# Last tile of a retention and two-layer kernel: roots and turns of single blocks, a new order of stores, and block moves on two queues

## The diff under test

The last two blocks of the last tile (5,2) and (5,3) get a root, a reciprocal and a turn each on their own, ahead of the work for the blocks (4,3) and later; `scale_out` moves between the two halves of `ln_high` of the next block. The 16 transfers that move the last tile are split: SyncE issues f = 0 and 1 for each i, GpSimd f = 2 and 3. SyncE issues its two for i = 0 before the store of block (4,2) and the other six after it. In the stage of tile 0 one `x2_low` on VectorE changes places with `take_up(1, 3)`.

```diff
--- before.py
+++ after.py
@@ -334,6 +334,7 @@
         normalized = sem("normalized")
         z_ready = sem("z_ready")
         ln_t_moved = [sem(f"ln_t_moved{i}") for i in range(PARTS)]
+        ln_t_high_moved = [sem(f"ln_t_high_moved{i}") for i in range(PARTS)]
         std_ready = sem("std_ready")
         rstd_ready = sem("rstd_ready")
         y2_done = sem("y2_done")
@@ -681,12 +682,12 @@
             for s in range(4):
                 sp.wait_ge(x2_stored[s], DMA * 2 * B)
 
-            def move_turned(t):
-
-                for i in range(PARTS):
+            def move_turned(t, parts=range(PARTS)):
+
+                for i in parts:
                     sp.wait_ge(z_ready, BLOCKS * t)
                     sp.wait_ge(ln_lo_ready, 2 * (BLOCKS * (t - 1) + i + 1))
-                    for f in range(PARTS):
+                    for f in range(PARTS if t + 1 < C_TILES else PARTS // 2):
                         sp.dma_start(ln_t[32 * f:32 * f + 32, i, :, :],
                                      z_of(t)[32 * i:32 * i + 32, :, f, :, :].rearrange("p k j c -> p k (j c)")).then_inc(
                                          ln_t_moved[i], DMA)
@@ -715,10 +716,12 @@
                 store_out(t - 1, 3)
                 for j in range(3):
                     if (t, j) == (C_TILES - 2, 2):
-                        move_turned(t + 1)
+                        move_turned(t + 1, (0,))
                     store_out(t, j)
                 if t + 2 < C_TILES:
                     move_turned(t + 1)
+                elif t + 1 < C_TILES:
+                    move_turned(t + 1, (1, 2, 3))
 
             tiles(stage_c)
             store_out(C_TILES - 1, 3)
@@ -826,6 +829,14 @@
                     store_x2(t, 2 + q, 0, q, c21_copied, q)
                 for q in range(2):
                     store_x2(t, q, 1, 2 + q, c12_copied, q)
+
+            for i in range(PARTS):
+                pool.wait_ge(z_ready, BLOCKS * (C_TILES - 1))
+                pool.wait_ge(ln_lo_ready, 2 * (BLOCKS * (C_TILES - 2) + i + 1))
+                for f in range(PARTS // 2, PARTS):
+                    pool.dma_start(ln_t[32 * f:32 * f + 32, i, :, :],
+                                   z_of(C_TILES - 1)[32 * i:32 * i + 32, :, f, :, :].rearrange("p k j c -> p k (j c)")).then_inc(
+                                       ln_t_high_moved[i], DMA)
 
 
         @block.tensor
@@ -1290,8 +1301,11 @@
                 n = t * BLOCKS + j
                 if t == 0:
                     act.wait_ge(turned, n * 2 + g + 1)
+                elif t + 1 < C_TILES:
+                    act.wait_ge(ln_t_moved[j], DMA * PARTS * t)
                 else:
-                    act.wait_ge(ln_t_moved[j], DMA * PARTS * t)
+                    act.wait_ge(ln_t_moved[j], DMA * (PARTS * (t - 1) + PARTS // 2))
+                    act.wait_ge(ln_t_high_moved[j], DMA * (PARTS // 2))
                 at_least(act, y2_done, n * 2 + g - 3)
                 act.activation(ln_t_hi[:, j % 2, 4 * g:4 * g + 4, :].rearrange("p k n -> p (k n)"), ln_source(t, j, g),
                                ACT.Copy).then_inc(ln_hi_ready, 1)
@@ -1320,6 +1334,13 @@
                 n, pair = (t - 1) * BLOCKS + 2 * q, slice(2 * q, 2 * q + 2)
                 act.wait_ge(d_squared, n + 2)
                 act.activation(std[:, pair], squares_sum[:, pair], ACT.Sqrt,
+                               bias=eps_col[:], scale=1.0 / F2).then_inc(pair_std_ready, 1)
+
+            def deviation_of_one(j):
+
+                t, one = C_TILES - 1, slice(j, j + 1)
+                act.wait_ge(d_squared, (t - 1) * BLOCKS + j + 1)
+                act.activation(std[:, one], squares_sum[:, one], ACT.Sqrt,
                                bias=eps_col[:], scale=1.0 / F2).then_inc(pair_std_ready, 1)
 
             def scale_out(t, j):
@@ -1425,27 +1446,38 @@
                     exponent(2, 1)
                     return
                 for j in range(BLOCKS):
+                    if not run_up_of(t, j):
+                        tail(t, j)
+                        continue
                     if j > 0:
                         scale_out(t, j - 1)
                     elif t > 1:
                         scale_out(t - 1, 3)
-                    if run_up_of(t, j):
-                        both_high(t, j)
-                    elif (t, j) != (C_TILES - 1, 3):
+                    both_high(t, j)
+                    last_up = (t + 1, j + 1) if j < 3 else (t + 2, 0)
+                    square_solu(*last_up)
+                    if j % 2 == 0:
+                        deviation_of_pair(t + 1, j // 2)
+                    copy_h(*run_up_of(t, j), 0)
+                    if run_up_of(t, j) == LAST_BLOCK:
                         both_high(*next_block(t, j))
-                    last_up = (t + 1, j + 1) if j < 3 else (t + 2, 0)
-                    if last_up[0] < C_TILES:
-                        square_solu(*last_up)
-                        if j % 2 == 0:
-                            deviation_of_pair(t + 1, j // 2)
-                    if run_up_of(t, j):
-                        copy_h(*run_up_of(t, j), 0)
-                        if run_up_of(t, j) == LAST_BLOCK:
-                            both_high(*next_block(t, j))
-                        if j % 2 == 1 and t + 2 < C_TILES:
-                            x2_high(t + 2, j // 2)
-                        copy_h(*run_up_of(t, j), 1)
-                        exponent(*run_up_of(t, j))
+                    if j % 2 == 1 and t + 2 < C_TILES:
+                        x2_high(t + 2, j // 2)
+                    copy_h(*run_up_of(t, j), 1)
+                    exponent(*run_up_of(t, j))
+
+            def tail(t, j):
+
+                if (t, j) == (C_TILES - 2, 2):
+                    deviation_of_one(2)
+                    square_solu(*LAST_BLOCK)
+                    deviation_of_one(3)
+                if (t, j) == LAST_BLOCK:
+                    scale_out(t, j - 1)
+                    return
+                ln_high(*next_block(t, j), 0)
+                scale_out(*((t, j - 1) if j else (t - 1, 3)))
+                ln_high(*next_block(t, j), 1)
 
             tiles(stage_c)
             scale_out(C_TILES - 1, 3)
@@ -1732,7 +1764,7 @@
 
             def normalize(t, j):
 
-                dve.wait_ge(pair_rstd_ready, 2 * (t - 1) + j // 2 + 1)
+                dve.wait_ge(pair_rstd_ready, 2 * (t - 1) + (j if (t, j) == LAST_BLOCK else j // 2 + 1))
                 dve.tensor_scalar(solu[:, j % 2, :], solu[:, j % 2, :], mean[:, j:j + 1], rstd[:, j:j + 1], ALU.add,
                                   ALU.mult).then_inc(normalized, 1)
 
@@ -1760,6 +1792,12 @@
 
                 dve.wait_ge(pair_std_ready, 2 * (t - 1) + q + 1)
                 dve.reciprocal(rstd[:, 2 * q:2 * q + 2], std[:, 2 * q:2 * q + 2]).then_inc(pair_rstd_ready, 1)
+
+            def invert_one(j):
+
+                n = 2 * (C_TILES - 2) + j
+                dve.wait_ge(pair_std_ready, n)
+                dve.reciprocal(rstd[:, j:j + 1], std[:, j:j + 1]).then_inc(pair_rstd_ready, 1)
 
             for u in range(PRODUCTS - UNITS, PRODUCTS):
                 down_low(u)
@@ -1831,8 +1869,8 @@
                     row_max(1, 3)
                     both_low(0, 3)
                     turn_up(1, 1)
+                    take_up(1, 3)
                     x2_low(2, 1)
-                    take_up(1, 3)
                     row_max(2, 0)
                     invert_pair(1, 1)
                     turn_up(1, 2)
@@ -1843,24 +1881,24 @@
                     take_up(2, 1)
                     return
                 for j in range(BLOCKS):
-                    if run_up_of(t, j):
-                        both_low(t, j)
-                    elif (t, j) != LAST_BLOCK:
+                    if not run_up_of(t, j):
+                        if (t, j) == (C_TILES - 2, 2):
+                            for k in (2, 3):
+                                invert_one(k)
+                                turn_up(t + 1, k)
+                        if (t, j) != LAST_BLOCK:
+                            both_low(*next_block(t, j))
+                        continue
+                    both_low(t, j)
+                    if j % 2 == 0:
+                        invert_pair(t + 1, j // 2)
+                    turn_up(t + 1, j)
+                    row_max(*run_up_of(t, j))
+                    if run_up_of(t, j) == LAST_BLOCK:
                         both_low(*next_block(t, j))
-                    if t + 1 < C_TILES:
-                        if j % 2 == 0:
-                            invert_pair(t + 1, j // 2)
-                        if (t + 1, j) != LAST_BLOCK:
-                            turn_up(t + 1, j)
-                        if (t + 1, j + 1) == LAST_BLOCK:
-                            turn_up(*LAST_BLOCK)
-                    if run_up_of(t, j):
-                        row_max(*run_up_of(t, j))
-                        if run_up_of(t, j) == LAST_BLOCK:
-                            both_low(*next_block(t, j))
```

(6 more changed lines are left out.)

## The program it belongs to

```python
def _moe2_ref(x, w_in, w_out, g_ln):          # x: 3072 x 512, w_in: 512 x 1024, w_out: 1024 x 512
    h = x @ w_in
    h_max = np.max(h, axis=-1, keepdims=True)
    e = np.exp(h - h_max)
    sm = e / (np.sum(e, axis=-1, keepdims=True) + 1e-09)
    solu = h * sm
    mu = np.mean(solu, axis=-1, keepdims=True)
    var = np.mean((solu - mu) ** 2, axis=-1, keepdims=True)
    ln = (solu - mu) / np.sqrt(var + 1e-06) * g_ln
    return (ln @ w_out).astype(np.float32)
```

## Where the time went without the edit

| | before |
|---|---|
| time, median of three | 978.58 us |
| the profiled execution: time / span | 977.8 / 976.0 us |
| TensorE busy | 942.0 us (97%) |
| VectorE / ScalarE / GpSimd busy | 643.0 / 521.4 / 136.2 us |
| two `down2` blocks without a gap, 928.60 to 934.06 and 934.06 to 939.52 | 5.46 us each |
| the first two `down2` blocks of the last tile, 943.57 to 956.33 | 12.76 us |
| the other two, 957.84 to 969.00 | 11.16 us |
| from the last matmul to the end of the span | 7.0 us |
| one root on ScalarE (L1322) / normalize (L1736) / turn (L1746) on VectorE | 0.30 / 0.81 / 1.25 us |
| one half block `ln_high` (L1296) / `ln_low` (L1751) | 0.62 / 0.69 us |
| granted TensorE clock, mean of the core | 0.992 |

### One profiled run, no edit

One profiled execution on the slowest core, in us unless ns is written; L12 is line 12 of the kernel. 1 busy time (PEld: TensorE's weight loads), 2 busy tenths in 40 slices (PEclk: granted clock), 3 DMA queues, 4 the chain that ended last, 5 costly groups with the idle time before them and its releaser, 6 DMA issues.

```text
span 976.0 us, 14650 instructions
## 1 busy us (share of the span) xinstructions
PE 942.0 (97%) x5334; PEld 832.4 (85%) x5334; DVE 643.0 (66%) x1064; ACT 521.4 (53%) x910; POOL 136.2 (14%) x170
## 2 busy tenths in 40 slices
PE   7979999999999999999999999999999999999986
PEld 4656787887899999999999999999888788888865
DVE  3777886776778654544678877678465776666631
ACT  3654654555465442433546555555677776666631
POOL 4314401101115510000062101010000000000000
PEclk9999999999999999999999999999999999999999
DMA  9747636536153513131453726430511245161442
GB/s 259 225 151 216 184 135 192 162 142 190 46 188 114 185 59 114 65 114 49 165 207 130 243 91 206 141 119 30 197 33 44 49 113 136 37 155 37 102 97 64
DMA packets 103847, 126.61 MB, mean 130 GB/s; under 512 B 8160, under 2 KB 84320, under 8 KB 103776
## 3 DMA queue, kind: packets, MB, share of 16 engines
q1 hardware_dynamic: 98320, 109.28, 36.5%
q0 software_dynamic: 4736, 15.73, 4.7%
q10 hardware_dynamic: 720, 0.66, 0.3%
HBM read 77.41 MB, written 37.75 MB: 118 GB/s over the span
## 4 chain that ended last, share of the span: by engine, by line
PE 78%; DVE 8%; issue 4%; DMA 3%; ACT 3%; SPq 2%; POOL 2%; DVEq 0%; ACTq 0%; POOLq 0%
PE psum L947 10%; PE psum L950 10%; PE psum L949 10%; PE psum L385 8%; PE psum L386 7%; PE psum L387 7%; PE psum L983 6%; PE psum L986 6%; PE psum L985 6%; PE psum L840 3%; PE psum L874 2%; PE psum L864 2%; PE psum L853 2%; DMA w_raw<-weights 1%; SPq L690 1%
## 5 line engine op out<-in xcount | busy, mean ns | idle before, releaser
L947 PE MATMUL psum<-xo_hi,w_hi 128*128 128x384 f32 x560 | 194.5, 347 | 6.0 <-DVE xo_lo L1620 2.1
L950 PE MATMUL psum<-xo_hi,w_lo 128*128 128x384 f32 x560 | 187.9, 336 | 0.0
L949 PE MATMUL psum<-xo_lo,w_hi 128*128 128x384 f32 x560 | 187.8, 335 | 0.0
L947 PEld LDWEIGHTS psum<-xo_hi,w_hi 128*128 128x128 f32 x560 | 105.5, 188 | 12.5 <-DVE xo_lo L1620 3.4
L949 PEld LDWEIGHTS psum<-xo_lo,w_hi 128*128 128x128 f32 x560 | 105.6, 189 | 0.6
L950 PEld LDWEIGHTS psum<-xo_hi,w_lo 128*128 128x128 f32 x560 | 105.4, 188 | 0.0
L1161 ACT ACTIVATE xo_hi<-b 128x768 fp32r<-128x768 f32 x84 | 70.6, 846 | 63.6 <-PE psum L986 51.9
L1514 DVE TENSOR_TENSOR xo_lo<-b,xo_hi 128x768 fp32r<-128x768 f32 x84 | 80.1, 955 | 34.1 <-ACT xo_hi L1161 33.9
L385 PE MATMUL psum<-w_out_hi,ln_t_hi 128*128 128x512 f32 x192 | 75.7, 394 | 7.1 <-DVE ln_t_lo L1751 7.1
L1634 DVE TENSOR_TENSOR psum<-psum,p_buf 128x384 f32<-128x384 f32 x48 | 27.1, 565 | 75.2 <-PE psum L950 75.2
L385 PE MATMUL psum<-w_in_hi,x_hi 128*128 128x512 f32 x192 | 75.3, 392 | 0.2
(11 more groups left out here) (139 smaller groups left out, 2024.4 us busy)
## 6 DMA issues: line engine op xcount, KB each, us to landing
act_dram<-act_buf SPq DMA_DIRECT2D x48, 384.0 KB, 2.4
b<-act_dram SPq DMA_DIRECT2D x48, 384.0 KB, 4.7
ln_t<-z SPq DMA_DIRECT2D x80, 128.0 KB, 3.0
kq_buf<-k_t SPq DMA_DIRECT2D x32, 192.0 KB, 2.7
kq_buf<-q_t SPq DMA_DIRECT2D x64, 96.0 KB, 3.0
q_dec<-q_t SPq DMA_DIRECT2D x32, 192.0 KB, 2.5
w_raw<-weights POOLq DMA_DIRECT2D x12, 512.0 KB, 4.4
x_dram<-x_tile SPq DMA_DIRECT2D x4, 1536.0 KB, 6.0
```

Of the source, the lines that this page charges most:

```text
L947: pe.matmul(dst, hi[:, cols], xo_hi[:, i, kc, :], start=i in (P1, P7) and kc == 0, stop=False, skip_group_check=True)
L949: pe.matmul(dst, hi[:, cols], xo_lo[:, i, kc, :], start=False, stop=False, skip_group_check=True)
L950: mm = pe.matmul(dst, lo[:, cols], xo_hi[:, i, kc, :], start=False, stop=kc == HK - 1, skip_group_check=True)
```

## A guess before measuring

TensorE was taken to bound the kernel up to 939.52, then the last tile's moves. Waits and lower clock, 4.05 + 1.84 + 1.51 less about 0.6, gave 6.8 us off: 971.8 us, range 969.8 to 976.0.

## Timing with the edit

The kernel needs nearly the same time, 0.37% less.

The changed kernel takes 975.43 us (median of 20 runs, 972.80 to 977.54); the kernel before, run beside it, takes 979.12 us. The ratio is 0.9963, 95% interval 0.9954 to 0.9972: 3.7 us less, where 6.8 were forecast. 971.8 us was predicted, and the time lies inside the range of 969.8 to 976.0, but the gain is little more than half of the forecast one: 0.37%, in the band within 0.5% that had a chance of 0.18, where 0.77 stood on faster by over 0.5%.

What follows compares the result with a forecast made beforehand.

Steps and rivals of the forecast that it cites:

- The moves start 4.5 us earlier: Last tile's moves: table load and first root fit before 928.3, so moves start at about 932.9 instead of 937.39.
- On two queues the issue halves, and the first part is there 4.6 to 5.6 us after the start: Last tile's transfers: issues shared by SyncE (0.69 us each) and GpSimd (0.72) bring the first part at 937.5 to 938.5.
- TensorE's first wait shrinks from 4.05 to between 0 and 1 us, and the clock stays up: Last tile's first block: the gap gets too short for the clock to fall, which had cost 1.84 us.
- The store of (4,2), no longer behind sixteen moves, frees the third block: Last tile: that store is issued near 939, so TensorE's 1.51 us wait before the third block goes.
- The sum: Last tile: 4.05 + 1.84 + 1.51 us, less about 0.6 left over, makes a gain of 6.8 us.
- The strongest way to the other side: Last tile: GpSimd's 512-byte pieces go slowly, first part no earlier, second opens 2 us gap: 980.5 us; slower by over 0.5%: 0.05.

## Afterwards

### Why the prediction was wrong

The main cause of the outcome: the early moves were spread over two queues that share the same DMA engines, so the part that TensorE waits for came no faster than a part that nobody needed yet. The first part, the four transfers that the first block of the last tile needs, took 8.27 us from issue to use where it had taken 4.77 us, and that ate 3.5 of the 4.7 us by which the moves started earlier. Its last transfer, on SyncE's queue, landed 7.55 us after its issue, while GpSimd's queue carried 0.73 MB, only 0.26 MB of it for the first part. Two kernels that differ by the queue alone, both with SyncE's moves all ahead of the store of block (4,2), show the cost. With two queues the first part took 8.16 us and TensorE waited 2.73 us for it; with all moves in order on SyncE's queue it took 6.28 us and TensorE waited 0.84 us. The stretch from the last exponential to the end fell from 47.70 to 46.43 us by it, though a new wait of 1.92 us for a store's buffer took part of the gain. A second cost came on top: SyncE's moves of the later parts, held behind that store, cost 1.76 us of the end.

Point by point:

- **The moves start 4.5 us earlier.** Right: 4.7 us. The table load and the first root fit ahead of the last block's mean, and the second root needs no second load. A table load lasts 1.28 us in every trace here. The Trainium skill, *ScalarE: Activation LUTs*, section *What ACT_TABLE_LOAD costs*, gives about 1283 ns, which agrees; the root followed directly behind it (load at 923.50, root at 924.80).
- **On two queues the issue halves, and the first part is there 4.6 to 5.6 us after the start.** Wrong, and this is the step that failed. GpSimd's issue was as quick as assumed (4.63 us for eight, 0.58 each). But issuing had not been the limit: the DMA engines were, at a share of 0.83 and 182 GB/s before and 0.83 to 0.96 and 163 to 186 GB/s after. GpSimd sent six moves of later parts behind its two of the first, and ten transfers of 128 KB were under way together. With those six held back until the first part had landed it took 6.36 us, and on SyncE's queue alone 6.28 us: halving the issue brought nothing. The Trainium skill, *DMA: Bandwidth & Descriptors*, section *Queues, rings and completion order*, says that each engine goes round-robin over the queue rows for which it has work, packet by packet. That late work on a second queue takes time from urgent work on the first, the runs show; the turns themselves no run shows. If they are taken by packet, GpSimd's larger packets (a mean of 2.9 KB against 0.75 KB on SyncE's queue) give its late work the larger share, as its 47.3% of the engines' time against 26.8% would fit; no kernel here tries this by itself.
- **The rest of the delay** is the store of block (4,1), which the earlier start put directly ahead of the moves in SyncE's queue. On one queue the first part took 6.28 us behind the store and 4.75 us ahead of it. The same section says that each engine consumes descriptors of a ring in order; the two runs agree. The prediction took the 4.8 us from a moment at which the queue was empty. With two queues the same exchange brought only 0.35 us, so there the sharing alone was the limit.
- **TensorE's first wait shrinks from 4.05 to between 0 and 1 us, and the clock stays up.** Wrong as a consequence: it shrank to 2.83 us, and the clock was granted at 0.50 behind it all the same, which cost 1.63 us where it had cost 1.84.
- **The store of (4,2), no longer behind sixteen moves, frees the third block.** Right: the wait of 1.51 us for it went. But the price stood in the same step, and I set it at nothing: SyncE's moves of the second part wait for that store, the store for ScalarE's copy, and the copy for the first part. The second part came 6.87 us after its issue and not 3 to 4, and TensorE waited 1.62 us for it. With SyncE's moves put ahead of the store alone, that wait was gone and the end 1.76 us shorter.
- **The sum.** The forecast left 0.6 us of the 7.40 us of waits and lower clock. Measured were 2.83 + 1.63 for the first part and 1.62 for the second, 6.08 us in all.
- **The strongest way to the other side** had the mechanism nearly right, that the first part comes hardly earlier and the second behind it opens a new gap, and the reason wrong: GpSimd's queue is not slow. Its first two moves landed about 5.0 us after their issue, ahead of SyncE's second. I gave it a low chance and no intermediate size; what was measured lies between it and the forecast.
- **Left out:** the exchange of two VectorE steps in the stage of tile 0. It removes 1.25 us of waiting for block (1,0), and alone gave a ratio of 0.9988 (0.9976 to 1.0000). Without it the miss would have been larger: the last tile gave 1.4 us of the 6.8. So it is in part luck that the time fell inside the range.

The two pieces make 2.7 us of the 3.7 measured (2.7 to 4.5 by the interval), so up to 1.8 us are not placed. The start of the second layer, where nothing had changed, lies anywhere between 693.4 and 698.0 us in the eight profiles, and no trace can settle a microsecond of the total against that: of the 4.3 us between the two spans, 2.29 lie ahead of it.

### What to carry to other kernels

Before transfers are spread over two queues, look at the DMA share and the GB/s of the stretch: at a share of 0.83, as here, the issue was not the limit, and a second queue only let late work take the place of urgent work. Keep transfers that are needed in turn in one queue in that order, and look at what stands in the queue in front of them once they start earlier. When a queue issues a store that waits for a copy, everything behind the store waits for all that the copy waits for. One queue has its price too: with all sixteen moves ahead of the store of (4,2), the third block waited 1.92 us for that store's buffer. That kernel still had the shortest end of those tried, and took 974.44 us against 979.48 us for the kernel before.

### What the runs showed of the hardware

- The time from issue to use of the same 512 KB was 4.75 to 4.77 us with an empty queue in front, 6.28 us behind one 256 KB store, and 7.92 to 8.27 us with six more transfers from GpSimd.
- Holding the later transfers back did not help in the end. The first part gained 1.9 us, and then twelve transfers at once made the second part take 10.0 us; the kernel was as slow as before (0.9994).
- Waits of TensorE of 2.73, 2.83, 4.05 and 4.27 us were followed by the lower clock; waits of 1.51, 1.62, 1.92 and 2.48 us were not.
- From the same instructions, the start of the second layer varied by 4.6 us between profiles. Stretches of the traces were compared from a common event, not from the start of the span.
